# VectorE, not ScalarE, makes the high parts of the last 64 tokens of q and k

### Which function is being tuned?

```python
# attention: q, k, v are (4, 8, 576, 64)
scores = 1/sqrt(64) * q @ k.T              # per head
scores = where(block_i >= block_j, scores, -1e9)      # blocks of 64 tokens
attn = exp(scores - max); attn = attn / (sum(attn) + 1e-9)
x = (attn @ v) as (2304, 512)
# layer 1: gate and value 512 -> 1536, then 1536 -> 512
x = (silu(x @ w_gate) * (x @ w_val)) @ w_out
# layer 2: 512 -> 2048, ELU, then 2048 -> 512
out = elu(x @ w2_in) @ w2_out
```

### What was edited?

The three ScalarE copies that make the high parts of the tail (one of k, 128x64, and one of q for each head, 64x64) are taken out, with their place in the order of `kq_hi_done`. VectorE makes them instead, in `tails_to_lo`, right ahead of the three subtractions that read them, with a copy and two multiplications by the scale. It now waits for the transpose itself (`kq_done`) and for the scores of the pair two before, and between the high and the low parts for its own three writes (`t_hi_done`).

```diff
-        KQ_HI_ORDER = (('q', 1), ('k', 1), ('t', 1))
+        KQ_HI_ORDER = (('q', 1), ('k', 1))
...
+        t_hi_done = sem("t_hi_done")
...
-            def tails_to_hi(n):
-                if not here(n):
-                    return
-                at_least(act, kq_done, kq_at["t", n])
-                kq_free(n)
-                bank, par = w_cols("t", P), n % 2
-                act.activation(k_hi[par][:, FULL:S], bank[:, 0:TAIL], ACT.Copy)
-                for h in range(2):
-                    last = act.activation(q_hi[par][half(h), NB - 1, half(h)], bank[half(h), TAIL:P], ACT.Copy,
-                                          scale=SCALE)
-                    if h == 1:
-                        last.then_inc(kq_hi_done, 1)
-
...
                 k_to_hi(n + 1)
-                tails_to_hi(n + 1)
...
             def tails_to_lo(n):
                 if not here(n):
                     return
-                at_least(dve, kq_hi_done, kq_hi_at["t", n])
+                at_least(dve, kq_done, kq_at["t", n])
+                if n > 1:
+                    at_least(dve, s_done, max(s_at[i, n - 2] for i in range(NG_S)))
                 bank, par = w_cols("t", P), n % 2
+                dve.tensor_copy(k_hi[par][:, FULL:S], bank[:, 0:TAIL]).then_inc(t_hi_done, 1)
+                for h in range(2):
+                    dve.tensor_scalar(q_hi[par][half(h), NB - 1, half(h)], bank[half(h), TAIL:P], SCALE, 0.0,
+                                      ALU.mult, ALU.add).then_inc(t_hi_done, 1)
+                dve.wait_ge(t_hi_done, 3 * n + 3)
                 dve.tensor_tensor(k_lo[par][:, FULL:S], bank[:, 0:TAIL], k_hi[par][:, FULL:S].bitcast(FP32),
                                   ALU.subtract)
```

### Where does the old version spend its time?

The page is one execution under the profiler, slowest core; times in us unless marked ns, Lnnn a source line. Parts: engine busy times, 40 slices in busy tenths (PEclk is TensorE's granted clock), DMA queues, the critical chain, the costliest instruction groups (busy, mean ns, idle before and its releaser), DMA issues. The chain is left out here.

```text
span 1013.3 us, 15146 instructions
## 1 busy us (share of the span) xinstructions
PE 995.2 (98%) x5742; PEld 922.8 (91%) x5742; DVE 670.0 (66%) x1065; ACT 468.8 (46%) x967; POOL 262.1 (26%) x256
## 2 busy tenths in 40 slices
PE   8999999988999999999999999999999999999998
PEld 7999999977999999999999998989889989989987
DVE  7888888887887744446544457788776455664453
ACT  6999999953443432214232125544443223332232
POOL 3677687684441000000000042234100100000000
PEclk9999999999999999999999999999999999999999
DMA  6445555446878585555555443667776455465532
GB/s 147 118 119 146 155 140 129 121 152 242 299 283 305 213 314 224 223 191 193 209 227 192 187 177 135 245 224 255 262 290 250 170 185 215 158 249 186 188 125 103
DMA packets 95863, 201.33 MB, mean 199 GB/s; under 512 B 62128, under 2 KB 72368, under 8 KB 82864
## 3 DMA queue, kind: packets, MB, share of 16 engines
q1 hardware_dynamic: 94736, 200.11, 56.7%
q10 hardware_dynamic: 1056, 0.26, 0.1%
HBM read 139.46 MB, written 56.17 MB: 193 GB/s over the span
## 5 line engine op out<-in xcount | busy, mean ns | idle before, releaser
L1038 PE MATMUL ps_h<-xs_hi,Wh 128*128 128x384 f32 x1680 | 431.7, 338 | 6.2 <-DVE kept L1506 2.0
L1038 PEld LDWEIGHTS ps_h<-xs_hi,Wh 128*128 128x128 f32 x1680 | 303.1, 188 | 30.7 <-issue 2.8
L1084 PE MATMUL ps_y<-Wo,u_hi 128*128 128x512 f32 x576 | 179.1, 392 | 0.0
L1038 PE MATMUL ps_h<-xs_lo_t,Wh 128*128 128x384 f32 x480 | 161.5, 336 | 0.0
L1065 PE MATMUL ps_y<-u_hi,Wo 128*128 128x512 f32 (+1 forms) x576 | 144.5, 337 | 3.3 <-DVE u_lo L1734 3.3
L1309 ACT ACTIVATE X<-X 128x768 f32<-128x768 f32 x84 | 70.8, 843 | 149.6 <-DVE X L1521 115.7
L1281 ACT ACTIVATE kept<-ps_h 128x384 f32<-128x384 f32 x60 | 29.1, 485 | 206.9 <-PE ps_h L1038 206.9
L1038 PE MATMUL ps_h<-xs_lo_b,Wh 128*128 128x384 f32 x360 | 120.8, 335 | 0.0
L1084 PEld LDWEIGHTS ps_y<-Wo,u_hi 128*128 128x128 f32 x576 | 105.8, 188 | 12.0
L1084 PE MATMUL ps_y<-Wo,u_lo 128*128 128x512 f32 x288 | 114.2, 397 | 0.0
L1065 PEld LDWEIGHTS ps_y<-u_hi,Wo 128*128 128x128 f32 x576 | 101.6, 189 | 10.5 <-issue 3.6
(11 more groups left out here) (100 smaller groups left out, 1671.5 us busy)
## 6 DMA issues: line engine op xcount, KB each, us to landing
Wh<-wh_kept SPq DMA_DIRECT2D x40, 1792.0 KB, 7.3
wh_kept<-Wh SPq DMA_DIRECT2D x19, 1792.0 KB, 8.5
Wo<-wo_kept SPq DMA_DIRECT2D x28, 1024.0 KB, 5.8
wo_kept<-Wo SPq DMA_DIRECT2D x14, 1024.0 KB, 6.5
raw<-in_moe_w_out SPq DMA_DIRECT2D x14, 512.0 KB, 4.2
o_sum<-o_both SPq DMA_DIRECT2D x32, 144.0 KB, 2.4
rcp_cols<-rcp_rows SPq DMA_DIRECT2D x32, 144.0 KB, 3.3
k_nat<-in_k SPq DMA_DIRECT2D x32, 128.0 KB, 2.6
```

Of the source, the lines that this page charges most:

```text
L1038: last = pe.matmul(bank(m, b), slot[:, part, w, kt, :], moving, start=first and kt == 0 and j == 0, stop=kt == 1 and j == 2, skip_group_ch ...
L1084: last = pe.matmul(ps_y[:, t * BANK:(t + 1) * BANK], u[r % 2][:, f, toks], slot[:, part, f, :], start=first_in_chunk(r) and f == 1 and j == 0,
```

### How long did it take before?

| what | value |
|---|---|
| time, median of 3 runs | 1015.62 us (1014.7 to 1016.37) |
| the profiled execution | 1015.13 us, span 1013.3 us |
| granted TensorE clock, mean | 0.998 |
| TensorE matmul / weight load busy | 995.2 us (98%) / 922.8 us (91%) |
| VectorE busy | 670.0 us (66%) |
| ScalarE busy | 468.8 us (46%) |
| GpSimd busy | 262.1 us (26%) |

### What was predicted before the run?

The loop through ScalarE and VectorE bounds attention: 0.6 us added, some 0.32 left after VectorE's pause, 0.15 after ScalarE's; over 15 periods 2.2 us, small pauses taking a little off. Forecast 1017.6 us, range 1013.5 to 1020.5.

### Faster or slower?

The edit hardly moved the run time (+0.35%).

The change makes the kernel slower: 1019.74 us (median of 7 runs, 1017.18 to 1020.04) against 1015.62 us, ratio 1.0035 with a 95% interval of 1.0023 to 1.0046, that is 2.3 to 4.7 us.

A forecast was written before the change was run, and what follows sets the result against it.

The forecast's parts named there:

- ScalarE and VectorE release each other, and their loop sets the period: Attention stage: ScalarE (busy 28.66 of 30 us) and VectorE (26.64) release each other several times per period, setting its length.
- What ScalarE gains it cannot keep: Attention: ScalarE sheds about 0.8 us per period, kept only until the next pair's first exponentials wait for VectorE's maxima.
- VectorE gets 0.6 us more: Attention, VectorE ahead of the next pair's maxima: three added operations, about 0.6 us; some 0.32 us left after its pause.
- its own pause ahead of some low parts: VectorE's one visible pause on the way to the maxima, 0.28 us at 91.06, ending earlier when ScalarE runs ahead.
- a pause of ScalarE: ScalarE's 0.17 us pause ahead of the copy at 93.53, which can take up part of the delay, leaving 0.15 us.
- Fifteen such periods make 2.2 us: Attention: 0.15 us lost in each of 15 full-loop periods makes 2.2 us; pauses too small to show take a little off.
- The rival: Attention: VectorE idle absorbs all added work, ScalarE's 0.28 us tail wait goes: 4.2 us saved, near 1011.4; faster-by-over-0.2% chance 0.22.

### Why the prediction came out as it did

The prediction said 1017.6 us, within 1013.5 to 1020.5, with "slower by over 0.2%" (0.38) and "within 0.2%" (0.40) about equally likely. Measured were 1019.74 us against 1015.62, a ratio of 1.0035. It came out slower by over 0.2%. Direction and range held, the step forecast was about half of what came (2.0 us forecast, 4.1 us between the medians, 3.6 by the ratio).

The main cause of the measured outcome: VectorE's three operations come at a point where ScalarE and TensorE soon wait for it. That costs twice. Once, in the second of the attention periods, TensorE's clock falls to 1.2 GHz, and the period takes 13.59 us and not 11.88; ten idle transposes that hold the clock up bring it back to 12.04. And in each later period some 0.14 us are lost, 1.64 us in the last 13 together. The first period lost 0.51 us, and kept that loss with the clock held up (11.21 us against 10.70).

- *ScalarE and VectorE release each other, and their loop sets the period.* Right. With three idle operations of the same sizes on VectorE at that point, and ScalarE left alone, the period went from 11.92 to 12.03 us and the kernel to 1.0019 times its time (1.0010 to 1.0027). With the same operations moved to a point where VectorE next waits for ScalarE, the period stayed at 11.91 and the ratio at 1.0003 (0.9993 to 1.0012). So the place of the work counts, not VectorE's load as such. TensorE stands in this loop too: its weight loads waited 0.34 us a period for VectorE's low parts.

- *What ScalarE gains it cannot keep.* Right. ScalarE's busy time in 30 us fell from 28.66 to 26.80, and between 30 and 150 us its waits for the row maxima rose from 0.5 to 7.2 us. The Trainium skill, "Perfetto Trace Analysis", section "Identifying the Most-Contended Engine", says to optimize the engine with the highest occupancy first. Between ScalarE and VectorE that was ScalarE here (28.66 us of 30 against 26.64), and for these two the runs do not bear the rule out: with work taken from ScalarE and put in VectorE's way to the maxima, the period grew.

- *VectorE gets 0.6 us more, of which 0.28 us of its own pause ahead of some low parts and 0.17 us of a pause of ScalarE give part back, 0.15 us per period.* Right in size, in part by luck: 0.63 us were added (91.69 to 92.32 us in one period), and the period went from 11.92 to 12.05 or 12.06. VectorE's 0.28 us did go. ScalarE's 0.17 us did not: it is still 0.16 us in the period shown, and between 30 and 150 us ScalarE's waits of this kind rose from 1.7 to 3.3 us. What gave way in its place were further waits of VectorE for ScalarE's high parts, which fell from 8.2 to 4.1 us, 0.41 us in each of the ten periods. The three operations take as long as the subtractions behind them, 0.22 us for the copy of 128x64 against 0.23. The Trainium skill, "VectorE: DVE Perf Modes", section "Why PSUM operands drop a tier", says that a float32 operand in PSUM keeps VectorE at its base rate; these lengths agree, though on so few columns they test it weakly.

- *Fifteen such periods make 2.2 us.* This is the step that failed. It counted all periods as alike. The other 13 lost 1.64 us between them and the first 0.51, near the 2.2 together, but the second lost 1.71 us. There TensorE, in the kernel before, waited 0.82 us once and kept its clock; with the change it waited 0.83 us and, three transposes later, 0.59 us more for the low parts of the tail, and from about 20.6 to 24.05 us its matmuls ran at half speed, the granted clock at 0.50 (1.2 GHz). With ten idle transposes put into those two waits, all else as in the change, the clock stayed at 1.00, the second period took 12.04 us and not the 13.63 of the change run beside it, and the kernel 1.0016 times the time of before (1.0007 to 1.0025) against 1.0030 (1.0018 to 1.0041) for the change. With only the first two tails on VectorE the kernel was already 1.0018 times as long (1.0009 to 1.0027), and with only these two back on ScalarE it was 1.0003 (0.9994 to 1.0012). The Trainium skill, "TensorE: Matmul & The Clock Gate", section "HAM oscillation — how this bites in real kernels", tells of a kernel whose TensorE falls back to the slow clock through its long waits for transfers; here the trace shows a fall behind much shorter waits, 0.83 and 0.59 us, for VectorE.

- *The rival, that VectorE's idle time takes in all the work and ScalarE's wait for the tail comes out of every period.* It did not happen. VectorE's idle time took in some 0.5 us of the 0.63 (the period grew by 0.13), but its pause of 0.41 us ahead of the low parts of 512 columns, at another place in the period, stayed; work put ahead of that pause cost nothing that the times show. ScalarE's wait for the tail did go, and waits for the maxima took its place.

What stays open: the steady loss shows less in the times than in the periods. With the tails of the first two pairs on ScalarE and the rest as in the change, 14 periods of 12.05 to 12.08 us should cost about 1.9 us (14 x 0.14), and the time rose by 0.3 us (-0.6 to 1.2). Three things on record can hide part of the loss. That profile has none of the longer periods that the kernel before shows (12.27 and 12.53, together 0.96 us over 11.92). Its first exponential began 0.67 us earlier. And its executions had a higher clock: 9 of 11 had a mean granted clock of 0.997 or 0.998, against 15 of 35 of the kernel before, which took 1015.28 us in such executions and 1016.12 in the others (medians). Among executions of 0.997 or more the difference is 0.7 us. Why fewer of its executions lost clock, and where, is not shown. In those longer periods of the kernel before VectorE waits for GpSimd's row sums, 0.80 and 1.07 us; that the slower loop gives GpSimd the time it lacks is argued and was not tried, and the change itself has such a wait of 1.25 us in its longer period of 12.90.

Also open is how often the clock falls near 20 us. It did in all three profiles of the kernels with VectorE making the first tails and TensorE left idle in its waits, and in none of the five others, but each is one execution.

### What carries over to other kernels?

Follow the engine that takes on the work up to the next point where another waits for it, and count only the pauses on that way; its idle share in the window (11% here) said nothing on that. Price the start of a pipeline by itself, since TensorE had waits there that the later periods did not have, and here a further wait of 0.59 us was followed by 3.4 to 6.8 us at half clock. Idle matmuls in such a wait are a cheap test, and here a cheap cure, of that part.

### What did the runs show of the hardware?

In the kernel before, one wait of 0.82 us with TensorE at work on either side left the clock at 2.4 GHz. Waits of 0.83 and 0.59 us with three transposes between them were followed by a fall to 1.2 GHz in three profiled executions of two kernels. Waits of 0.82 and 0.51 us with seven transposes and six score products between them, in the kernel with three idle operations on VectorE, were not: the granted clock stayed at 1.00 from 14 to 30 us. So it is not the number of waits alone that counts.

The half-speed stretch was not of one length: about 3.4 us in both profiles of the change, and 6.8 us with only the first two tails moved, although the waits ahead of it were the same to 0.01 us.
